# Second-part weights in pieces, another order of routing beside an expert, a shorter leaky value, and expert subtracts on VectorE

### What does this kernel compute?

```python
def _attn_ref(q, k, v, i_gate, f_gate, o_gate):          # (4, 8, 768, 40)
    for t in range(S):
        kt, vt, qt = (k[:, :, t], v[:, :, t], q[:, :, t])
        m_new = np.maximum(f_gate[:, :, t] + m, i_gate[:, :, t])
        f_stab = np.exp(f_gate[:, :, t] + m - m_new)
        i_stab = np.exp(i_gate[:, :, t] - m_new)
        m = m_new
        C = f_stab[:, :, None, None] * C + i_stab[:, :, None, None] * np.einsum('bhd,bhe->bhde', vt, kt)
        n = f_stab[:, :, None] * n + i_stab[:, :, None] * kt
        h_tilde = np.einsum('bhde,bhe->bhd', C, qt)
        nq = np.einsum('bhd,bhd->bh', n, qt)[:, :, None]
        denom = np.maximum(np.abs(nq), 1.0)
        o = 1.0 / (1.0 + np.exp(-o_gate[:, :, t]))
        y[:, :, t] = o * h_tilde / denom

def _moe_ref(x, w_gate, w1, w2):       # x (3072, 320), 8 experts, w1 (8, 320, 1024), w2 (8, 1024, 320)
    cap = N // E                       # 384
    flat = (x @ w_gate).flatten()
    for idx in np.argsort(-flat):
        tok, e = (int(idx) // E, int(idx) % E)
        if assigned[tok] >= 0 or counts[e] >= cap:
            continue
        assigned[tok] = e
        counts[e] += 1
    for e in range(E):
        mask = assigned == e
        out[mask] = np.maximum(x[mask] @ w1[e], 0.0) @ w2[e]

def _moe2_ref(x, w_in, w_out, alpha):  # w_in (320, 2048), w_out (2048, 320)
    h = x @ w_in
    g = np.maximum(h, 0.0) + alpha * np.minimum(h, 0.0)
    return g @ w_out
```

### What was edited?

The second-part weights are loaded one piece behind each tile's loads, not in one bulk load. GpSimd weighs the next tile's values before it makes the low piece of this one. VectorE, not GpSimd, subtracts the high halves of the expert weights; GpSimd fetches rows as soon as they are listed. The leaky value is x + (1 - alpha) relu(-x), which needs one ScalarE pass fewer. The match of rows is three operations, not 24, and the steps of the search, the reopening of experts and the turning of rows stand at other places of the order. The renaming of `neg_alpha` to `rest_alpha` (now 1 - alpha) and of the semaphores is left out here.

```diff
@@ -382,21 +381,26 @@
 
             sp.wait_ge(consts, 1)
 
-            def load_raw():
-
-                sp.wait_ge(gates_ready, 5)
-                sp.wait_ge(peak3_ready, 3)
-                sp.dma_start(wi_raw[:, :, :], w_in[0:2 * P, :].rearrange("(t p) f -> p t f", p=P)).then_inc(raw_in, 16)
-                sp.dma_start(rest_raw[0:REST, :], w_in[2 * P:DM, :]).then_inc(raw_in, 16)
-                sp.dma_start(rest_raw[REST:P, :], w_in[2 * P:DM, :]).then_inc(raw_in, 16)
-                sp.dma_start(wo_raw[:, :, :], w_out.rearrange("(j p) d -> p j d", p=P)).then_inc(raw_in, 16)
+            def load_raw(c, b):
+
+                i = B * (c - 1) + b
+                fs = bass.ds(PW * i, PW)
+                sp.wait_ge(prep_hi, 2 * i + 2)
+                sp.dma_start(wi_raw[:, :, fs], w_in[0:2 * P, fs].rearrange("(t p) f -> p t f", p=P)).then_inc(raw_in[b], 16)
+                sp.dma_start(rest_raw[0:REST, fs], w_in[2 * P:DM, fs]).then_inc(raw_in[b], 16)
+                sp.dma_start(rest_raw[REST:P, fs], w_in[2 * P:DM, fs]).then_inc(raw_in[b], 16)
+                sp.dma_start(wo_raw[:, bass.ds(i, 1), :], w_out[bass.ds(P * i, P), :].rearrange("(j p) d -> p j d", p=P)).then_inc(raw_in[b], 16)
 
             for b in range(B):
                 load_tile(0, b)
-            load_raw()
-            with sp.Fori(1, NCH) as c:
+            sp.wait_ge(gates_ready, 5)
+            sp.wait_ge(peak3_ready, 3)
+            with sp.Fori(1, NCH - 1) as c:
                 for b in range(B):
                     load_tile(c, b)
+                    load_raw(c, b)
+            for b in range(B):
+                load_tile(NCH - 1, b)
 
 
             sp.wait_ge(y_done, NT)
@@ -485,21 +489,20 @@
                 pool.tensor_tensor(fstate[:, n, :, :], state[:, b, :, :], bc(fade[:, c, b, :], 2 * D1),
                                    ALU.mult).then_inc(faded, 1)
 
-            def low_piece(c, b):
-
-                i = B * (c - 1) + b
+            def low_piece(i, odd):
+
                 fs = bass.ds(PW * i, PW)
-                pool.wait_ge(prep_hi, 2 * i + 1)
+                pool.wait_ge(prep_hi, 2 * i + 9)
                 pool.sem_inc(waited, 1)
                 pool.tensor_tensor(wo_lo[:, bass.ds(i, 1), :], wo_raw[:, bass.ds(i, 1), :], wo_hi[:, bass.ds(i, 1), :].bitcast(F32),
                                    ALU.subtract).then_inc(prep_lo, 1)
-                pool.wait_ge(prep_hi, 2 * i + 2)
+                pool.wait_ge(prep_hi, 2 * i + 10)
                 pool.sem_inc(waited, 1)
                 pool.tensor_tensor(wi_lo[:, :, fs], wi_raw[:, :, fs], wi_hi[:, 0:2, fs].bitcast(F32),
                                    ALU.subtract).then_inc(prep_lo, 1)
                 pool.wait_ge(prep_lo, 3 * i + 6)
                 pool.sem_inc(waited, 1)
-                pool.tensor_tensor(wi_hi[REST:P, 2, fs], rest_raw[REST:P, fs], rest_hi[REST:P, b % 2, :].bitcast(F32),
+                pool.tensor_tensor(wi_hi[REST:P, 2, fs], rest_raw[REST:P, fs], rest_hi[REST:P, odd, :].bitcast(F32),
                                    ALU.subtract).then_inc(prep_lo, 1)
                 pool.wait_ge(prep_lo, 3 * i + 7)
                 pool.sem_inc(waited, 1)
@@ -508,34 +511,14 @@
             pool.wait_ge(gates_ready, 5)
             for b in range(B):
                 weigh_values(0, b)
+            weigh_values(1, 0)
             with pool.Fori(1, NCH - 1) as c:
                 for b in range(B):
-                    weigh_values(c, b)
-                    low_piece(c, b)
-            for b in range(B):
+                    weigh_values(*nxt(c, b))
+                    low_piece(B * (c - 1) + b, b % 2)
+            for b in range(1, B):
                 weigh_values(NCH - 1, b)
 
-
-            def low_in(e, t):
-                pool.wait_ge(whi_ready, 6 * e + t + 1)
-                pool.sem_inc(waited, 1)
-                if t < 2:
-                    pool.tensor_tensor(w1_lo[:, t, :], s1[:, t, :], w1_hi[:, t, :].bitcast(F32), ALU.subtract).then_inc(wlo_ready, 1)
-                else:
-                    pool.wait_ge(rows_in, 16 * CT * (e + 1))
-                    pool.sem_inc(waited, 1)
-                    pool.wait_ge(wlo_ready, 6 * e + 3)
-                    pool.sem_inc(waited, 1)
-                    pool.tensor_tensor(w1_hi[REST:P, 2, :], s1[REST:P, 2, :], w1_hi[REST:P, 2, :].bitcast(F32),
-                                       ALU.subtract).then_inc(wlo_ready, 1)
-                    pool.wait_ge(wlo_ready, 6 * e + 4)
-                    pool.sem_inc(waited, 1)
-
-            def low_out(e, t):
-                js = slice(3 * t, min(3 * t + 3, J1))
-                pool.wait_ge(whi_ready, 6 * e + t + 4)
-                pool.sem_inc(waited, 1)
-                pool.tensor_tensor(w2_lo[:, js, :], s2[:, js, :], w2_hi[:, js, :].bitcast(F32), ALU.subtract).then_inc(wlo_ready, 1)
 
             def fetch_rows(e):
 
@@ -563,21 +546,12 @@
                 pool.wait_ge(out_sent, 16 * CT * (e + 1))
                 pool.sem_inc(out_free, 1)
 
-            def get_expert(e):
-                low_in(e, 0)
-                low_in(e, 1)
-                fetch_rows(e)
-                low_out(e, 0)
-                low_in(e, 2)
-                low_out(e, 1)
-                low_out(e, 2)
-
             pool.sem_inc(out_free, 1)
             for n in range(2):
                 pool.wait_ge(x_out[n], 32 * NT // 2)
-            get_expert(0)
+            fetch_rows(0)
             with pool.Fori(0, E - 1) as e:
-                get_expert(e + 1)
+                fetch_rows(e + 1)
                 send_out(e)
             send_out(E - 1)
 
@@ -763,7 +737,7 @@
                           skip_group_check=True).then_inc(up_ready, 1)
 
             def first_up(e):
-                pe.wait_ge(wlo_ready, 6 * e + 4)
+                pe.wait_ge(wlo_ready, 6 * e + 3)
                 up(0, w1_hi, w1_lo, 0, xT_hi, xT_lo, xe_ready, 3 * e)
 
             def expert(e, more, route):
@@ -806,25 +780,27 @@
                     if route:
                         count(ph, j)
                 up(J1, wi_hi, wi_lo, 0, yT_hi, yT_lo, y_ready, 3 * e)
+                if route:
+                    raise_base(ph, J1 - 1)
                 up(J1 + 1, wi_hi, wi_lo, 1, yT_hi, yT_lo)
                 for j in range(J2):
                     if j + 2 < J2:
                         up(J1 + j + 2, wi_hi, wi_lo, j + 2, yT_hi, yT_lo)
                     if j == J2 - 1 and more:
                         first_up(e + 1)
-                    if route and j < 3:
+                    if route and 1 <= j < 3:
                         raise_base(ph, J1 + j - 1)
-                    if route and j == 3:
-                        count_taken(ph)
                     if route and j == 4:
                         rank_members(ph)
                     if route and j == 8:
                         list_tokens(ph)
-                    if more and 11 <= j < 14:
-                        turn_rows(e + 1, j - 11)
                     down2(j)
                     if route and j < 2:
                         count(ph, J1 + j)
+                    if route and j == 2:
+                        count_taken(ph)
+                    if more and 11 <= j < 14:
+                        turn_rows(e + 1, j - 11)
 
             for t in range(3):
                 turn_rows(0, t)
@@ -889,16 +865,17 @@
 
                 i = B * (c - 1) + b
                 fs = bass.ds(PW * i, PW)
+                act.wait_ge(raw_in[b], 64 * c)
                 act.copy(wo_hi[:, bass.ds(i, 1), :], wo_raw[:, bass.ds(i, 1), :]).then_inc(prep_hi, 1)
                 act.copy(wi_hi[:, 0:2, fs], wi_raw[:, :, fs])
                 act.wait_ge(prep_lo, 3 * i + 1)
                 act.copy(rest_hi[REST:P, b % 2, :], rest_raw[REST:P, fs])
                 act.copy(wi_hi[0:REST, 2, fs], rest_raw[0:REST, fs]).then_inc(prep_hi, 1)
 
+            act.sem_inc(prep_hi, 8)
             decays(0, 0)
             for b in range(B):
                 step(0, b)
-            act.wait_ge(raw_in, 64)
             with act.Fori(1, NCH - 1) as c:
                 for b in range(B):
                     step(c, b)
@@ -935,9 +912,7 @@
 
                     act.activation(h_hi[:, k % 3, :], acc, ACT.Relu).then_inc(act_ready, 1)
                 else:
-                    act.activation(g_neg[:, k % 3, :], acc, ACT.Relu, scale=-1.0).then_inc(neg_ready, 1)
-                    act.wait_ge(neg_ready, J2 * e + k - J1 + 1)
-                    act.activation(acc, acc, ACT.Relu).then_inc(act_ready, 1)
+                    act.activation(g_neg[:, k % 3, :], acc, ACT.Relu, scale=-1.0).then_inc(act_ready, 1)
                     act.wait_ge(leaky_ready, J2 * e + k - J1 + 1)
                     act.copy(h_hi[:, k % 3, :], g_act[:, k % 3, :]).then_inc(g_hi, 1)
 
@@ -1151,17 +1126,19 @@
 
                 dve.wait_ge(taken_count, ph + 1)
                 ch.link(dve.tensor_reduce(cnt_sb[:, :], TAKEN.rearrange("p (c e) -> p e c", e=E), X, ALU.add))
```

(89 more changed lines are left out.)

### What does the profiler show before the change?

One profiled execution on the slowest core, in us unless ns is written; L12 is line 12 of the kernel. 1 busy time (PEld: TensorE's weight loads), 2 busy tenths in 40 slices (PEclk: granted clock), 3 DMA queues, 4 the chain that ended last, 5 costly groups with the idle time before them and its releaser, 6 DMA issues.

```text
span 1092.0 us, 20456 instructions
## 1 busy us (share of the span) xinstructions
PE 919.2 (84%) x7118; PEld 855.8 (78%) x7118; DVE 551.5 (51%) x1521; ACT 381.1 (35%) x860; POOL 286.4 (26%) x295
## 2 busy tenths in 40 slices
PE   2779998989941898998798899889889989987996
PEld 2678888888831787888798788889788878987996
DVE  6524333443464356546555655654555565465343
ACT  5214222332202134424513432451352344235253
POOL 5304433445102301600610240051034016005201
PEclk9866656667755798999899999999989989999998
DMA  9964333333004003102100400300040031022000
GB/s 221 273 136 103 82 74 74 91 89 81 22 16 128 10 2 116 40 1 89 50 18 0 132 23 0 115 22 18 13 124 18 0 115 40 0 70 67 19 2 19
DMA packets 101171, 68.61 MB, mean 63 GB/s; under 512 B 67792, under 2 KB 91856, under 8 KB 100752
## 3 DMA queue, kind: packets, MB, share of 16 engines
q1 hardware_dynamic: 88368, 50.82, 17.6%
q10 hardware_dynamic: 10080, 8.65, 2.5%
q0 software_dynamic: 2688, 8.65, 2.5%
HBM read 59.46 MB, written 8.65 MB: 62 GB/s over the span
## 4 chain that ended last, share of the span: by engine, by line
PE 59%; DVE 12%; ACT 8%; issue 7%; POOL 5%; SPq 4%; DMA 1%; ACTq 1%; POOLq 1%; DVEq 0%
PE bank L747 13%; PE bank L749 11%; PE bank L748 11%; PE bank L656 6%; PE bank L693 5%; DVE g_act L1228 4%; DVE by_row L1183 3%; PE bank L761 2%; ACT h_hi L942 2%; PE bank L762 2%; PE bank L648 2%; PE bank L633 2%; ACT bank L940 2%; ACT g_neg L938 2%; SPq L377 2%
## 5 line engine op out<-in xcount | busy, mean ns | idle before, releaser
L523 POOL TENSOR_TENSOR w_lo<-s,w_hi 128x1024 fp32r<-128x1024 f32 x16 | 37.6, 2355 | 497.5 <-ACT w_hi L914 497.5
L1228 DVE SCALAR_TENSOR_TENSOR g_act<-g_neg,neg_alpha,bank 128x384 f32<-128x384 f32 x128 | 78.4, 613 | 102.4 <-ACT bank L940 101.5
L747 PE MATMUL bank<-wo_hi,h_hi 128*128 128x320 f32 x384 | 129.1, 336 | 0.3 <-DVE h_lo L1231 0.2
L749 PE MATMUL bank<-wo_hi,h_lo 128*128 128x320 f32 x384 | 122.7, 320 | 0.0
L748 PE MATMUL bank<-wo_lo,h_hi 128*128 128x320 f32 x384 | 122.4, 319 | 0.0
L1231 DVE TENSOR_TENSOR h_lo<-g_act,h_hi 128x384 fp32r<-128x384 f32 x128 | 80.5, 629 | 74.1 <-ACT h_hi L942 74.1
L942 ACT CAST h_hi<-g_act 128x384 fp32r<-128x384 f32 x128 | 65.6, 513 | 120.5 <-DVE g_act L1228 120.5
L938 ACT ACTIVATE g_neg<-bank 128x384 f32<-128x384 f32 x128 | 62.5, 488 | 108.4 <-PE bank L762 108.3
L936 ACT ACTIVATE h_hi<-bank 128x384 fp32r<-128x384 f32 x64 | 31.5, 492 | 188.4 <-PE bank L762 188.4
L747 PE MATMUL bank<-yT_hi,wi_hi 128*128 128x384 f32 x256 | 92.1, 360 | 0.1
L748 PE MATMUL bank<-yT_lo,wi_hi 128*128 128x384 f32 x256 | 90.1, 352 | 0.0
(11 more groups left out here) (197 smaller groups left out, 2079.3 us busy)
## 6 DMA issues: line engine op xcount, KB each, us to landing
s<-w SPq DMA_DIRECT2D x8, 1280.0 KB, 9.2
s<-w SPq DMA_DIRECT2D x8, 1024.0 KB, 5.2
s<-w SPq DMA_DIRECT2D x24, 256.0 KB, 6.3
sig<-o ACTq DMA_DIRECT2D x6, 640.0 KB, 9.2
q_in<-qT SPq DMA_DIRECT2D x48, 80.0 KB
q_wide<-qT SPq DMA_DIRECT2D x48, 80.0 KB
k_in<-kT SPq DMA_DIRECT2D x48, 80.0 KB
k_row<-k SPq DMA_DIRECT2D x48, 80.0 KB
```

The source lines that it names most:

```text
L523: pool.tensor_tensor(w1_lo[:, t, :], s1[:, t, :], w1_hi[:, t, :].bitcast(F32), ALU.subtract).then_inc(wlo_ready, 1)
L747: pe.matmul(acc, ah, bh, start=start, stop=False, skip_group_check=True)
L749: return pe.matmul(acc, al, bh, start=False, stop=stop, skip_group_check=True)
L1228: dve.scalar_tensor_tensor(out=g_act[:, n, :], in0=g_neg[:, n, :], scalar=neg_alpha[:, j:j + 1], in1=acc, op0=ALU.mult, op1=ALU.add).then_ ...
```

### How long did it take before?

| what | value |
|---|---|
| time, median of three runs | 1102.79 us |
| profiled execution, its own time | 1093.76 us |
| its span | 1092.0 us |
| TensorE matmul busy | 919.2 us (84%) |
| VectorE busy | 551.5 us (51%) |
| ScalarE busy | 381.1 us (35%) |
| GpSimd busy | 286.4 us (26%) |
| mean granted TensorE clock | 0.863 |
| TensorE waits for the first expert's rows (L741), once | 14.8 us |
| TensorE waits for hidden rows (L747, second part), all | 0.3 us |
| VectorE subtract of 384 columns (L1231), mean of 128 | 629 ns |

### Did it help?

The kernel now needs 13.1% less time.

The changed kernel took 955.88 us (median of four runs, 953.56 to 964.18) beside 1102.28 us before; the ratio is 0.8687, with a 95% interval of 0.8633 to 0.874. The forecast was 1010 us, in 965 to 1050: the gain is 146 us, not 93. The two executions that were traced took 1093.76 and 955.49 us, so a sum over traces comes to 138 us.

The account below looks back on a forecast made before the run. TensorE was taken to bound the kernel, losing time to short waits and a lower granted clock. First stage 41, first search 10 and experts 42 us sum to 93; 1102.8 less 93 is about 1010 us, likely 965 to 1050.

Parts of the forecast that it names:

- 26 us of waits: First stage: about 13 of 15.1 us of TensorE's waits for weighed values and 13 of 14.5 us for tile loads go.
- 15 us for the clock: First stage: 15 us added for fewer gaps, as the granted clock is only 0.65 while the low pieces are made.
- The pieces: First stage: loading the second-part weights in pieces removes about 13 of the 14.5 us of TensorE's tile-load waits.
- 1.5 us per expert: Experts: a charge for VectorE taking six subtracts per expert late in the second part, 10 us in all.
- a third at 2.7 us: Experts: a third of the match takes eight operations of 335 ns, 2.7 us; as one operation at most 1.7 us.
- 38 us of waits: Experts: of 53 us of TensorE waits for the match, flags and the turning of rows, 38 us go.
- 14 us for the clock: Experts: the clock of 0.89 around the match gives some 2 us for each of seven experts, 14 us.
- The first search alone: Routing before the first expert: rows fetched without waiting for staged weights, and matching in three operations, give 10 us.
- The shorter leaky value: Experts: it hardly counts, since TensorE waits only 0.3 us for hidden rows.

### Why was the forecast too small, point by point?

The direction was right, two of its sizes were wrong, and one of its costs had the wrong sign. Two causes make most of the 146 us: GpSimd's order in the first stage (81 us when it is the only change), and the expert subtracts that left GpSimd (34 to 43 us by the launch times when they are put back in either of two orders; 25 to 42 us in the traces, counted from the end of the first stage).

**The first stage.** The forecast took away 26 us of waits, added 15 us for the clock, and came to 41 us. The stage lost 72 us: 24 us of TensorE's idle time, which the forecast had right, and 48 us of its busy time for the same 1368 matmuls, which is the clock. This was the mis-sized term: 15 us in the sum, 48 us measured. The wait for the weighed values was only 0.3 to 1.7 us a tile, 15.1 us in 15 waits, but it came back with nearly every tile, about every 12 us. One tile of the kernel before shows what followed it (TensorE: start, us, line, operation; then the stretch behind it, with the granted clock third from the end):

```profile
196.98 0.96 PE L648 MATMUL bank<-vw,k_row 128*104 128x82 f32 x8 [0.68 <-POOL vw L475]
...
198.57 3.55 PE L656 MATMUL bank<-v_in,probs 128*128 128x41 f32 x16
```

```profile
198.00:204.00 6.00, 6.00 (x34) 5.77 (x35) 1.65 (x6) 0.53 (x2) 0.80 (x2) 0.56 0.06 22
```

and the changed kernel in the same place of a tile:

```profile
187.67 1.98 PE L630 MATMUL bank<-v_in,probs 128*128 128x41 f32 x16
```

Sixteen matmuls take 3.55 us behind the wait and 1.98 us without one. A granted clock of 0.50 is 1.2 GHz, one of 1.00 is 2.4 GHz. The tiles with the wait ran at 0.66 on the whole; the changed kernel runs its tiles at 1.00 in 6.8 us each, until a tile load comes late: after a wait of 2.05 us that ended at 161.7 us its clock is 0.50 from 165 to 175 us. The row was in view before: at 0.65, with TensorE busy 50 of 55 us, the stage's busy time itself could shrink by a third. I priced the waits and added a token for the clock, where the clock was the larger part.

The same loss is still in the changed kernel. Its three waits for tile loads come to only 4.2 us, but behind them the clock is 0.50 from 65 to 75 us, 0.56 to 0.66 from 105 to 135 and 0.50 from 165 to 175. From 105 to 135 us TensorE is busy all the time; why the clock stays down that long isn't shown.

With GpSimd's order alone the kernel took 1021.88 us and the clock rose to 0.84. With the loads in pieces alone it took 1078.43 us, the wait and the clock of 0.65 stayed. With both it took 1025.65 us. So the order is the cause. The pieces, for which the forecast had 13 us, are worth 24 us alone and nothing measurable beside the new order. A likely reason is that tiles at full clock come faster than loads: the 13 transfers that SyncE issues per tile take some 9 us (tile loads followed one another at 135 to 144 and 144 to 153 us in the changed kernel), and a tile 6.8 us. What would come of the pieces with fewer transfers wasn't tried.

**The subtracts.** The forecast charged VectorE 1.5 us per expert, 10 us in all, for taking them. This step had the wrong sign, because it put at nothing what GpSimd's subtracts did to VectorE. A cost may be there (TensorE's wait for the low half of the transposed rows rose from 12.8 to 20.2 us in the experts, though the steps around it moved too; the six subtracts took 7.3 us of VectorE per expert, where the forecast had about 9 and its own scaling, over 6144 columns, gives 10), but it is small beside what GpSimd no longer holds up. With the subtracts back on GpSimd, behind the fetch of the rows, the kernel took 998.45 us, and with the fetch between them 989.46 us, beside 955.88 us. With them behind the fetch TensorE waited 53.5 us for that low half, beside 22.5 us, and never for GpSimd itself. While GpSimd subtracts, VectorE's operations with two SBUF inputs stand until a subtract ends: a subtract of 384 columns took 4.49 us there, and 0.56 us in all 128 cases of the changed kernel:

```profile
L1222 DVE TENSOR_TENSOR h_lo<-g_act,h_hi x128: 557/558/562, 319.2 to 941.5; 128x384 fp32r<-128x384 f32 x128
```

(minimum, median and maximum in ns). The mean of 629 ns before was the sign of it, over an undisturbed 558. The Trainium skill, in "SBUF — State Buffer", section "SBUF: two separate sides", says of the port pair that VectorE and GpSimd share that it is an exclusive lock and no split of bandwidth: whichever starts first has it for the whole instruction, and a VectorE operation with two SBUF inputs waits for a GpSimd operation that reads SBUF. The traces agree in the main: operations that started inside GpSimd's subtract took 2.16 to 4.49 us, one that started in its gap 0.36, and reduces with one input 0.34 beside it. One operation went otherwise: it started 0.19 us ahead of the subtract by the record and took 3.04 us all the same. By that rule of the Trainium skill the sum would have had a gain in place of a charge.

**The match of rows.** The forecast put a third at 2.7 us from eight operations of 335 ns each. That was the wrong reading of a mean: operations of one engine overlap in the record, and eight undisturbed ones of 248 ns take 1.39 us from the first start to the last end. The mean of 335 came from single ones of up to 2358 ns, held up by GpSimd. With 24 operations put back into the changed kernel it took 965.19 us, and TensorE's wait for the match in the experts was 9.2 us, beside 25.5 us before and 5.7 us with the wide operation. So the wide operation is worth about 10 us of time, and most of the wait went with other parts of the change: two of its 3.6 us per expert were GpSimd's subtract. The wait had the right name and the wrong owner.

**What the forecast had right.** The idle time of the first stage, and that most of the waits for the match and for flags would go. In the experts it put 38 us of waits, less the 10 us of charge, and 14 us for the clock; TensorE's idle time there fell by 42 us and its busy time by 18 us. It left out the waits for members and for taken rows, 11 us before and gone after. The first search alone gave 7 us, not 10, nearly all of it the wait for the first expert's rows (14.8 us before, 8.8 after, 14.9 with two subtracts put back ahead of the fetch). The shorter leaky value doesn't show: TensorE waited 0.3 us for the second part's hidden rows before, and 0.2 us for hidden rows of any kind after.

**What stays open.** With the subtracts on GpSimd and the rest of the experts' part in place, the kernel is still 27 to 36 us faster than with the first stage's part alone. How the 17 us or more beyond the match split between the new order of the search, the fetch and the leaky value wasn't tried. The stages are read from one trace of each kernel, and the same first stage ended at 234 to 247 us in four traced kernels, so single stages are known to some 10 us.

### What carries over to other kernels?

A short wait that returns with every tile is priced by the clock of the stretch around it, not by its own length: when TensorE is busy nine tenths of a stretch at a clock of 0.65, ask first what keeps the clock down. When a wait is put down to one engine, look at what the other engine of a shared port did in that moment; a mean above the shape's undisturbed time (629 against 558 ns) is the hint. And a chain's length is read from start to end, not from a mean times a count.

### What did the runs show of the hardware that was not expected?

- The same 16 matmuls took 3.55 us after a wait of 0.68 us and 1.98 us without one; a tile took about 12 us with such a wait and 6.8 us at full clock.
- A GpSimd subtract of 1024 columns takes 2.34 us against 1.23 us on VectorE, and one of VectorE's operations took up to 4.49 us when two of them stood back to back.
- Of VectorE's operations beside GpSimd's subtract, those with one SBUF input differed: a reduce took 0.34 us as ever, but a comparison in bfloat16 with one tensor input (the match) took up to 2.36 us in place of 0.25, and a cast of three columns (tokens) 2.06 us in place of 0.17.
